# A recurrent layer, an MLP and routed experts on one core: 160 increments on TensorE's sequencer, an earlier transpose of one tile, and another engine's last waits

## The edit

It puts ten semaphore increments on TensorE's queue in each of the 16 slots of the turn `i == NG`, between the hidden matmuls and the output matmuls; nothing waits on that semaphore. It calls `first_rows_early(1)` straight after `first_rows_early(0)`, ahead of the last ranks. On GpSimd it drops, for the last expert, the waits for the scatters with their `yo_free` increments, and the three final waits; SyncE has these final waits in its own queue instead.

```diff
+    PAGE_PAD = 160
...
+        spaced = sem("spaced")
...
                 for c in range(CH):
                     load_part(n + c)
+            for m in range(MT):
+                sp.wait_ge(scat2[m], 16 * NE)
...
-                for m in range(MT):
-                    pool.wait_ge(scat2[m], 16 * (e + 1))
-                    pool.sem_inc(yo_free[m], 1)
-
-            for m in range(MT):
-                pool.wait_ge(scat2[m], 16 * NE)
+                if e < NE - 1:
+                    for m in range(MT):
+                        pool.wait_ge(scat2[m], 16 * (e + 1))
+                        pool.sem_inc(yo_free[m], 1)
...
+            def place(n):
+
+                for _ in range(n):
+                    pe.sem_inc(spaced, 1)
...
+                    if i == NG:
+                        place(PAGE_PAD // NF)
...
                         first_rows_early(0)
+                        first_rows_early(1)
...
-            for m in range(1, MT):
-                first_rows_early(m)
+            first_rows_early(2)
```

## The program it belongs to

```python
for t in range(S):                                   # B=2, H=8, S=768, D=48
    cur = einsum('bhd,bhe->bhde', u * k[t], v[t])
    y[t] = einsum('bhd,bhde->bhe', r[t], state + cur)
    state = w[t][..., None] * state + einsum('bhd,bhe->bhde', k[t], v[t])
x = y.transpose(0, 2, 1, 3).reshape(1536, 384)
x = relu(x @ w_in) ** 2 @ w_out                      # 384 -> 2048 -> 384
expert = argmax(x @ w_gate)                          # 8 experts, softmax weight gate
# the tokens of an expert take places in order, up to 384
out[token] = gate[token] * (relu(x[token] @ w1[expert]) @ w2[expert])   # 384 -> 1024 -> 384
```

## Where the time went without the edit

| quantity | before |
|---|---|
| time, median of 3 runs (lowest to highest) | 469.66 us (467.79 to 470.15) |
| profiled execution, its own time | 468.2 us |
| its span in the trace | 466.2 us |
| PE busy | 440.6 us, 95% |
| DVE busy | 313.3 us, 67% |
| ACT busy | 251.4 us, 54% |
| POOL busy | 52.4 us, 11% |
| chain that ended last | PE 83%, DVE 9%, issue 3%, ACT 2%, DMA 1% |
| mean granted clock | 0.988 |

### Its profile

One profiled execution on the slowest core, in us unless ns is written; L12 is line 12 of the kernel. 1 busy time (PEld: TensorE's weight loads), 2 busy tenths in 40 slices (PEclk: granted clock), 3 DMA queues, 4 the chain that ended last, 5 costly groups with the idle time before them and its releaser, 6 DMA issues.

```text
span 466.2 us, 15105 instructions
## 1 busy us (share of the span) xinstructions
PE 440.6 (95%) x6263; PEld 418.8 (90%) x6263; DVE 313.3 (67%) x786; ACT 251.4 (54%) x515; POOL 52.4 (11%) x64
## 2 busy tenths in 40 slices
PE   4799999999999999999999999989999789999993
PEld 3688999999999999999999999989998679899993
DVE  4988955866687767787768648566548976678410
ACT  2265765446544664456356565572548865686420
POOL 6000000000000100010001000211030423421201
PEclk9999999999999999999999999988999999999998
DMA  7717976760410131000000094524676999420000
GB/s 259 276 63 257 334 241 244 279 235 4 147 45 1 37 116 76 3 36 4 3 3 19 20 312 164 170 85 136 225 240 184 340 332 279 142 60 1 30 17 27
DMA packets 35644, 63.44 MB, mean 136 GB/s; under 512 B 3980, under 2 KB 21950, under 8 KB 35568
## 3 DMA queue, kind: packets, MB, share of 16 engines
q1 hardware_dynamic: 33264, 57.88, 36.9%
q0 software_dynamic: 2304, 4.47, 2.6%
HBM read 50.77 MB, written 14.19 MB: 139 GB/s over the span
## 4 chain that ended last, share of the span: by engine, by line
PE 83%; DVE 9%; issue 3%; ACT 2%; DMA 1%; SPq 0%; POOL 0%; DVEq 0%; POOLq 0%; ACTq 0%
PE bank L683 21%; PE bank L669 20%; PE pair L588 6%; PE bank L885 5%; PE bank L838 4%; PE pair L550 3%; PE pair L853 3%; PE bank L853 3%; PE bank L892 3%; PE pair L838 3%; DVE KRW L1153 2%; DVE AD L1172 2%; DVE W L1122 2%; PE pair L609 2%; PE pair L644 1%
## 5 line engine op out<-in xcount | busy, mean ns | idle before, releaser
L669 PE MATMUL bank<-XH,W 128*128 128x256 f32 x576 | 119.0, 283 | 0.0
L683 PE MATMUL bank<-W,GH 128*128 128x384 f32 x372 | 98.9, 347 | 0.0
L669 PEld LDWEIGHTS bank<-XH,W 128*128 128x128 f32 x576 | 94.6, 188 | 0.7
L669 PE MATMUL bank<-XL,W 128*128 128x256 f32 x288 | 80.5, 280 | 0.0
L1018 ACT ACTIVATE RB<-bank 128x256 f32<-128x256 f32 x96 | 36.7, 382 | 55.8 <-PE bank L669 55.2
L683 PEld LDWEIGHTS bank<-W,GH 128*128 128x128 f32 x372 | 62.0, 188 | 1.2
L683 PE MATMUL bank<-W,GL 128*128 128x384 f32 x186 | 62.7, 337 | 0.0
L1209 DVE TENSOR_TENSOR GL<-GG,GH 128x256 fp32r<-128x256 f32 x96 | 40.4, 421 | 28.9 <-ACT GH L924 28.4
L924 ACT ACTIVATE GH<-GG 128x256 fp32r<-128x256 f32 x96 | 40.1, 418 | 36.1 <-PE bank L683 34.4
L588 PE MATMUL pair<-KRW 48*64 48x32 f32 (+1 forms) x2304 | 46.1, 228 | 10.9 <-DMA KRW<-in_krw 5.7
L588 PEld LDWEIGHTS pair<-KRW 48*64 48x64 f32 (+1 forms) x2304 | 40.4, 142 | 17.6 <-DVE KRW L1154 6.8
(11 more groups left out here) (162 smaller groups left out, 693.7 us busy)
## 6 DMA issues: line engine op xcount, KB each, us to landing
raw<-in_moe_w SPq DMA_DIRECT2D x23, 768.0 KB, 7.6
stage<-in_moe_w SPq DMA_DIRECT2D x9, 768.0 KB, 7.6
KRW<-in_krw SPq DMA_DIRECT2D x12, 512.0 KB, 6.3
slots<-X SPq DMA_DIRECT2D x8, 579.0 KB, 5.6
VV<-in_v SPq DMA_DIRECT2D x12, 288.0 KB, 6.9
KRW<-in_krw SPq DMA_DIRECT2D x12, 256.0 KB, 6.5
stage<-in_moe_w_in SPq DMA_DIRECT2D x4, 768.0 KB, 6.9
stage<-in_moe_w_out SPq DMA_DIRECT2D x4, 768.0 KB, 7.2
```

The lines of the kernel that those rows point to most:

```text
L669: last = nc.tensor.matmul(bank[4 + f % 2][:, 0:2 * P], win[wa][:, c, f * P:(f + 1) * P], xa[:, c, :], start=n == 0, stop=n == 3 * KM - 1)
L683: last = nc.tensor.matmul(bank[6 + m][:, 0:DM], ga[(NF * g + f) % G3][:, cols], wout[wa][:, f, :], start=f == 0 and n == 0, stop=f == NF - ...
```

## Expected

The prediction took TensorE as the bound around the change and summed 0.3 (placement) + 0.2 (early rows) + 0.5 (end) = 1.0 us off 469.66, so 468.7 us, range 466.0 to 471.5.

## On the chip

Change in run time: -1.0%.

The changed kernel takes 463.87 us (median of 6 runs, 463.0 to 465.9) against 469.31 us (6 runs, 467.79 to 470.28): ratio 0.9895, 95% interval 0.9871 to 0.9919, that is 5.4 us less. On a second chip the ratio was 0.9896 (0.9864 to 0.9929).

What follows compares the result with a forecast made beforehand.

Steps and rivals of the forecast that it cites:

- The second tile's early rows: Before the last ranks: transposes fill TensorE's 0.59 us wait, ranks start 0.7 us later, VectorE's chain then limits; 0.2 us won.
- The end: After GpSimd's last scatter lands: a few waits and increments move to SyncE or go, worth about 0.5 us.
- Placement: In the experts: the increments could give back a late arrival of the experts' code; 0.3 us counted.
- The increments' own cost: Last MLP turn: 160 increments are sequencer work and cost zero while the sequencer stays ahead of the array.
- The way to the other side: Last MLP turn: increments reach the array, 160 cost 3.2 us, less 0.7 gained, giving 472.2 us; chance of slower 0.20.

## Review

### Why the prediction was wrong

The kernel became 5.4 us faster. In the traces of before and after, 5.1 us apart, three things make this up. GpSimd's closing drain, 3.0 us, now runs beside the last scatter and not behind its landing: 1.8 us. This is the largest part that an experiment shows both in its trace and in the times. Waits of TensorE for its code in the experts are shorter: 1.1 us, and by the times perhaps up to 2. The gating of the last group is 2.5 us shorter, of which 2.0 are a fall of TensorE's clock to 1.2 GHz that the trace after doesn't have. How much of this is the edit's and how much the chance of two executions is open: the times give it 1.4 us or nothing. The start was 0.3 us longer. The forecast was 1.0 us, 468.7 us with a range from 466.0 to 471.5.

**The second tile's early rows, 0.2 us.** The prediction saw TensorE's wait of 0.59 us ahead of the ranks, put the second tile's six transposes at about 1.3 us, and so let the ranks start 0.7 us later and won 0.2 us. The step that failed is that it carried over the durations of the trace before unchanged. In that trace the clock went to half as this wait began and stayed there for 6.83 us, and the 1.3 us are the price of six such records at half clock. At full clock they took 0.67 us, and the ranks started 5.84 us behind the mark (the record of VectorE's wait for the last rows) in both kernels, not later at all. The late rows' eight matmuls, the last rows added for the first expert, started 1.4 us sooner behind the mark and took 1.67 us instead of 2.74: together the 2.5 us of the gating, 14.78 against 12.31 us. The rows before had shown the clock: the same group of transposes took 0.39 us ahead of the wait and 0.64 us behind it.

Two traces of the changed kernel itself give the price of the fall: 14.35 us of gating in the one in which the clock fell, 12.31 us in the other, so 2.0 us. Issuing the first tile's transposes a second time, which moves nothing and adds six records, gave 12.31 us as well, so without a fall the order alone is worth nothing; with one, the moved rows took 14.35 us against 14.5 to 14.8 in the three traces that kept the order.

The fall is not the price of the wait. In two of the three traces that have the wait, the clock fell before it; with the wait filled it fell in one of seven; and all four falls came 283.31 us after the clock's rise, in just those traces in which the program reached the gating at a certain time after that rise. Timed, moving the rows alone gave a ratio of 0.9970 (0.9945 to 0.9996) and the useless repetition 0.9969 (0.9949 to 0.9990), about 1.4 us. But the end with the moved rows took as long as the end alone (0.9956 and, on another chip, 0.9942, against 0.9944). So whether moving the rows makes the fall rarer stays open, and the 2.0 us in this pair of traces can be luck.

**The end, 0.5 us.** The prediction priced the waits and increments that leave GpSimd, at 0.1 us each. The step that failed is what stands behind them: a drain of 3.0 us that could not start before the landing. It had the 5 us from the last scatter's issue to the end in view and did not ask what fills them. With this edit alone the stretch from ScalarE's last instruction to the end was 5.67 instead of 7.49 us, 1.8 us, and the time was 466.19 against 468.82 us (ratio 0.9944, 0.9923 to 0.9966).

**Placement, 0.3 us, "mostly a hope".** The reading was that TensorE's expert waits are VectorE's weight splits and none is code. That is where it failed: the split named as releaser was merely the last event before the wait ended, and the weights that the first matmul needed had been ready 3 us earlier. In those waits a branch on TensorE's queue lasts 2.5 to 4.5 us and ends 1.3 to 1.5 us after a fetch of its code lands; a branch of the kernel before without such a fetch lasts 0.4 us at most. With the increments the waits are 3.9 instead of 4.9 us in all, and the experts' stretch is 0.8 to 1.1 us shorter. With the increments alone the same pattern appears (136.5 against 137.5 us); with 256 of them, a whole fetch, the waits are back in their old places. In times the increments are worth 1.4 us by the medians and 2.2 us by the ratios on one chip; whether they also avoid falls of the clock behind the long waits stays open.

**The increments' own cost, zero.** Right. In the last MLP turn TensorE is busy for 34.00 of 34.00 us in both kernels, and from the first MLP matmul to the mark it is 271.41 us without and 271.46 with them. They stand 0.15 us apart beside the matmuls. The way to the other side, 20 ns of the array for each (an estimate that no row had given), did not happen.

**The range.** Two of the three gains were sized from the instructions that move and not from what they hold up, so its low end, 466.0 us, left no room for a drain of 3.0 us or for waits on code.

### What to carry to other kernels

In a thin stretch of short matmuls and waits, compare the same matmul on both sides of a fall of the granted clock before carrying its duration into a sum. A fall differs between executions: before a gap in the work is blamed for it, set every trace beside the time at which the clock rose, and price it by the average of timed runs. Look at what a queue still has to do after its last wait, and let an engine with a short closing drain do the waiting. A wait at a branch that no data explains is checked against the code fetches before the named releaser is believed; shifting the code moves such waits, and has to be tried anew after every change ahead of it. Gains of single edits need not add up: try them together in pairs too.

### What the runs showed of the hardware

GpSimd's closing drain takes 3.0 us after everything has landed and 4.2 us when it starts just ahead of the last scatter; started early it is 1.2 us longer and still ends sooner. The drains of ScalarE, VectorE and SyncE take 0.45, 0.51 and 0.01 to 0.12 us, TensorE's 3.1 us.

A standalone increment takes 0.15 us of TensorE's sequencer; ten in a 2.1 us slot did not reach the array.

A branch on TensorE's queue that had to wait for its code lasted 2.5 to 4.5 us, in 22 cases in ten traces, and went on 1.3 to 1.5 us after the 16 KB had landed.

The clock's fall in the gating lasted 6.83 us in all four traces that had it, each time 283.31 us after the clock had come up, and in the changed kernel it once came with no wait ahead of the ranks. TensorE was then busy for 6.27 us in the 7 us from 305, as in traces without the fall (6.26 and 6.27 us). It differs from one execution to the next of the same kernel: of the changed kernel's six first runs four had a mean clock of 0.998 or more and took 463.0 to 464.0 us, and the two at 0.993 and 0.996 took 464.5 and 465.9 us.
